# A routed transformer block on one core: expert order by load, two early tiles, and weight loads that start without waiting for the first gather

## The chip, the cores and the metric

The kernel is one program on one core of one Trainium2 chip. The metric is its time on the device in microseconds. Five engines take part, each with its own instruction stream: PE (TensorE, matmuls), VectorE (DVE), ScalarE (ACT), GpSimd (POOL) and SyncE (SP, which only issues transfers). They meet at semaphores.

## The reference

Three stages follow each other on 2304 tokens of 512 numbers, all in float32:

```python
# 1: attention, 4 batches x 8 heads x 576 positions x 64, causal by blocks of 64
scores = where(block_i >= block_j, scale * q @ k.T, -1e9)
x = softmax(scores) @ v                      # then [2304, 512]
# 2: a dense layer, w_in [512, 2048], w_out [2048, 512]
h = x @ w_in
x = (h - tanh(h)) @ w_out
# 3: experts, E = 8, w1 [8, 512, 1024], w2 [8, 1024, 512]
do_compute = x @ w_skip > 0
xc = x[do_compute]
logits = xc @ w_gate
e_idx = argmax(logits, axis=1)
gate_w = softmax(logits)[e_idx]
for e in range(E):
    mask = e_idx == e
    y[mask] = gate_w[mask] * (relu(xc[mask] @ w1[e]) @ w2[e])
out = x; out[do_compute] = xc + y
```

Which tokens go to which expert depends on the data, so the number of tiles of the third stage is known only on the chip, after the second stage.

## The kernel before

Every float32 product is made of three matmuls on a rounded high part and a rest (`hi*hi`, `hi*lo`, `lo*hi`), in `three` (L1096 to L1100). So every operand is split: ScalarE writes the high part (`high`, L552), VectorE the rest.

*Attention* runs over 16 pairs of heads (L1060 to L1094) and isn't touched.

*The dense layer* works on 8 chunks of 288 tokens (`each_chunk`, L306). In a chunk PE goes through 16 slices f of the hidden width: `hidden(c, f)` makes a slice, ScalarE takes its tanh (L644), VectorE makes `g` and its two parts (L845 to L851), and `output(c, f-2)` adds it into the result. Between the slices of chunk c, PE does the small work for the routing of chunk c-1: `logits` at f = 2, `turn_rows` at f = 3 to 5, `rank` at f = 5. VectorE runs `choose(c-1)` at f = 3 and `place_tokens(c-1)` at f = 6: the best expert of each token, its rank among that expert's tokens by a product with a triangular matrix, and its place in the list of that expert. GpSimd writes the records (token number, gate weight) to those places in HBM with an indirect transfer (`list_tokens`, L476), and SP stores the rows of the chunk to the output (`store_rows`, L366). For the last chunk there is no next chunk to hide this in: logits, choice, ranks, lists and tables follow one after another (L1172 to L1178 on PE, L868 to L903 on VectorE).

*The experts.* VectorE works out tables from the counts (L874 to L903), on one partition: for each tile j of 128 tokens where its records lie (`tab_base`) and which expert it belongs to (`tab_e`), the number of the last tile (`last_of`), which weight halves are converted beside which tile (`tab_halves`), and after how many finished tiles a half may be overwritten (`tab_free`). Every expert counts for at least one tile (L881). A tile passes through these steps:

- GpSimd fetches the records (`fetch_rec`), gathers the rows from the output in HBM into the one buffer `xg` (`fetch`), and copies both into a ring (`keep`). It does so for three tiles before the loop, and for tile j+3 in body j of the loop, ahead of the store of tile j (L533 to L546).
- PE transposes `xg` (`turn_xe`), makes the first product (24 matmuls in two groups of 12, `first_product`; the kind `we,xe_hi` comes 16 times, `we,xe_lo` 8 times), transposes its result (`turn_he`) and makes the second product (24, `second_product`). In its loop (L1230) body j holds `turn_he(j)`, `first_product(j+1)`, `turn_xe(j+2)`, `second_product(j)`.
- ScalarE copies each result out of PSUM (`out_xe`, `out_he`, `out_ht`), VectorE makes the rests (`low_xe`, `low_ht`) and the result `y_rows` (`finish`, L924), and GpSimd scatters it to the output (`store`, L520).

An expert's weights are two halves of 2 MB, w1 and w2; half h = 2e is w1 of expert e and h = 2e+1 its w2. SP loads each half in four pieces, two in flight, into `w_half`, which holds two halves (`load_half`, L379). ScalarE and VectorE convert a half into one of four slots of `we` (`high_half`, L627; `low_half`, L859), so half h takes the slot of h-4, and the load of half h takes the raw buffer of h-2 once that is converted (`w_split`). ScalarE converts halves between `out_ht(j)` and `out_he(j+1)`, as `tab_halves` says, and before one it waits until the second products of the expert two before are done (`y_done` against `tab_free`, L631). The first expert's halves are loaded during the last chunk of the dense layer (L393), half 0 is converted at its end (L654, ahead of the copies of the chunk's result in L658) and half 1 after the last rows (L667). The loads of the second expert's weights start when the rows of the last chunk are stored and the first gather has landed (L396, L397).

Of the kernel before, what the change touches and what calls it, by code (L numbers as in the profile page):

```python
# [16 lines left out]
F32 = mybir.dt.float32  # L17
# [7 lines left out]
P = 128  # L25


def routed_transformer_block(
# [29 lines left out]
    NTAB = MAXT + NE + 3  # L58
    SLOTS = NE * TOK
# [112 lines left out]
    tile_j = sb("tile_j", [1, NTAB, NE], F32)  # L172
    upto = sb("upto", [1, NE, NE], F32)
# [28 lines left out]
    he_hi = sb("he_hi", [P, F2T, P], F32R)  # L202
    sb = placer(WORK_AT)
    xg = sb("xg", [P, DM], F32)
    x_keep, rec_keep = sb("x_keep", [P, RING, DM], F32), sb("rec_keep", [P, RING, 2], I32)
    rec_ahead = sb("rec_ahead", [P, 2], I32)
    rec_next, rec_now = sb("rec_next", [P, 2], I32), sb("rec_now", [P, 1], I32)
    c_cnt, c_nt, c_end = sb("c_cnt", [1, NE], F32), sb("c_nt", [1, NE], F32), sb("c_end", [1, NE], F32)
    c_gt, c_up = sb("c_gt", [1, NE, MAXT], F32), sb("c_up", [1, NE, NE], F32)
    c_le, c_st = sb("c_le", [1, NTAB, NE], F32), sb("c_st", [1, NTAB, NE], F32)  # L210
    c_e, c_s, c_b = sb("c_e", [1, NTAB], F32), sb("c_s", [1, NTAB], F32), sb("c_b", [1, NTAB], F32)
    tab_base, tab_e = sb("tab_base", [1, NTAB], I32), sb("tab_e", [1, NTAB], I32)
    c_h = sb("c_h", [1, NTAB], F32)
    last_of = sb("last_of", [1, 1], I32)

    tab_halves = sb("tab_halves", [1, NTAB], I32)

    tab_free = sb("tab_free", [1, NE, 2], I32)
    xe_hi, xe_lo = sb("xe_hi", [P, KC, P], F32R), sb("xe_lo", [P, KC, P], F32R)
    y_rows = sb("y_rows", [P, DM], F32)  # L220
    he_lo = sb("he_lo", [P, F2T, P], F32R)
# [12 lines left out]
    with ctx:  # L234
# [48 lines left out]
        counted, tab_ready = sem("counted"), sem("tab_ready")  # L283
        w_piece = [sem("w_piece0"), sem("w_piece1")]
# [45 lines left out]
        def _(sp):  # L330
# [48 lines left out]
            def load_half(e, half):  # L379
                h = 2 * e + half  # L380
# [13 lines left out]
            load_half(0, 0)  # L394
            load_half(0, 1)
            store_rows(NCH - 1)  # L396
            sp.wait_ge(xg_in, 16)  # L397
            with sp.Fori(1, NE) as e:
                for half in range(2):
                    wait_apart(sp, w_split, 2 * e - 1 + half)  # L400
                    load_half(e, half)

        @block.gpsimd
        def _(pool):
# [80 lines left out]

            with pool.Fori(0, NCH - 1) as c:
                list_tokens(c)
            pool.wait_ge(g_used, FT * NCH)
# [6 lines left out]
            pool.wait_ge(tab_ready, 1)  # L495
# [23 lines left out]

            def store(j):  # L520
                pool.tensor_copy(rec_now[:], rec_keep[:, bass.ds(j % RING, 1), 0]).then_inc(rec_at_hand, 1)
                wait_apart(pool, rec_at_hand, j + 1)
                wait_apart(pool, y_ready, j + 2)
                pool.indirect_dma_start(
                    out=out, out_offset=bass.IndirectOffsetOnAxis(ap=rec_now[:].bitcast(U32), axis=0),
                    in_=y_rows[:], in_offset=None, bounds_check=TOK - 1, oob_is_err=False,
                ).then_inc(y_out, 16)
                wait_apart(pool, y_out, 16 * j + 16)
                pool.sem_inc(y_free, 1)
# [3 lines left out]
            for j in range(3):  # L533
                if j > 0:
                    pool.wait_ge(xe_turned, j)
                    pool.wait_ge(kept, j)
                fetch(j)
                keep(j)
            last_tile = number(pool, last_of[0:1, 0:1], MAXT + NE - 2)
            with pool.Fori(0, last_tile) as j:  # L540
                wait_apart(pool, xe_turned, j + 3)
                wait_apart(pool, kept, j + 3)
                fetch(j + 3)
                keep(j + 3)
                store(j)
# [4 lines left out]
        def _(act):  # L550
# [75 lines left out]

            def high_half(h, free=None):  # L627

                wait_apart(act, w_ready, h + 1)
                if free is not None:  # L630
                    wait_apart(act, y_done, number(act, free, NTAB))  # L631
                for i in range(PIECES):
                    cols = slice(PW * i, PW * i + PW)
                    high(we[:, bass.ds(h % 4, 1), 0, cols].rearrange("p o n -> p (o n)"),
# [628 lines left out]
```

## Time and profile before

| | |
|---|---|
| time, median of 3 runs | 899.46 us (898.41 to 899.86) |
| the profiled execution | 899.37 us, its span 897.6 us |
| mean granted clock of TensorE | 0.967 |
| PE busy | 840.5 us, 94% |
| PEld (weight load) busy | 720.1 us, 80% |
| VectorE busy | 479.8 us, 53% |
| ScalarE busy | 328.9 us, 37% |
| GpSimd busy | 258.4 us, 29% |
| transfers | 66.77 MB, 74 GB/s over the span |

The span is the stretch of the profile from the first to the last instruction of the core; the time of an execution is 1.8 us more here. A "busy" share is an average over three very different stages. The granted clock says at what share of its full rate TensorE was allowed to run in a stretch: 1.00 is 2.4 GHz, 0.50 is 1.2 GHz. A row of the timeline or of a group names the line, the engine, the operation, what it writes and reads, how often it comes, and in brackets how long the engine was idle before it and what ended that.

### The profile page before, as it was taken

What the parts mean: (1) busy time and instruction counts of PE and PEld (TensorE: products, weight loads), DVE (VectorE), ACT (ScalarE), POOL (GpSimd) and SP (SyncE); (2) the same over time, 40 slices, a digit from 0 to 9 for tenths busy, and PEclk for the clock granted to TensorE, in tenths of its full rate; (3) what the DMA queues carried; (4) which work ended last, traced back from release to release, by engine and by line L of the source; (5) the groups of instructions that cost most, each with busy time, mean ns of one, the idle gap of its engine ahead of it and who ended that gap; (6) DMA issues with size and microseconds to landing.
All of it is one profiled execution on the core that took longest, in us unless ns stands there. A gap on an engine that the chain in (4) does not pass through costs nothing.

```text
span 897.6 us, 18924 instructions
## 1 busy us (share of the span) xinstructions
PE 840.5 (94%) x6038; PEld 720.1 (80%) x6039; DVE 479.8 (53%) x1224; ACT 328.9 (37%) x852; POOL 258.4 (29%) x329
## 2 busy tenths in 40 slices
PE   6999999979999999999999999999749779999993
PEld 3555555549999999999999999999637658888882
DVE  4788888866544443444444445444623565556161
ACT  3777777741121211212112121221414555545250
POOL 4777777768301000010100101001122313233331
PEclk9999999999999999999999999999759989999998
DMA  8244444314100000000000000006033655665100
GB/s 174 60 103 103 101 102 104 77 49 111 44 1 28 0 26 0 9 18 0 26 0 18 9 0 26 1 20 196 28 119 106 210 190 201 215 215 193 61 23 8
DMA packets 83194, 66.77 MB, mean 74 GB/s; under 512 B 63163, under 2 KB 63163, under 8 KB 83153
## 3 DMA queue, kind: packets, MB, share of 16 engines
q1 hardware_dynamic: 77824, 60.56, 23.8%
q0 software_dynamic: 4144, 5.38, 1.8%
q8 instruction: 25, 0.41, 0.2%
q10 hardware_dynamic: 1184, 0.30, 0.2%
q14 instruction: 17, 0.13, 0.0%
HBM read 60.86 MB, written 9.08 MB: 78 GB/s over the span
## 4 chain that ended last, share of the span: by engine, by line
PE 91%; DVE 2%; DMA 1%; issue 1%; ACT 1%; POOL 1%; ACTq 0%; POOLq 0%; DVEq 0%; SPq 0%
PE psum L1099 66%; PE psum L1007 6%; PE psum L1029 6%; PE psum L978 5%; PE psum L963 2%; PE psum L1135 2%; PE psum L1209 1%; PE psum L1143 1%; PE psum L1186 1%; ACT we L552 1%; DVE neg_max L729 1%; DMA q_rows<-in_q_dram 1%; DVE x_lo L777 0%; DMA lists<-rec,slot_i 0%; POOL probs L455 0%
## 5 line engine op out<-in xcount | busy, mean ns | idle before, releaser
L644 ACT ACTIVATE tanh_h<-psum 128x288 f32<-128x288 f32 x128 | 52.5, 410 | 312.9 <-PE psum L1099 312.9
L1099 PE MATMUL psum<-x_hi,wi_hi 128*128 128x288 f32 x512 | 155.0, 303 | 2.8 <-ACT x_hi L552 1.6
L1099 PE MATMUL psum<-x_lo,wi_hi 128*128 128x288 f32 x512 | 152.2, 297 | 0.0
L1099 PE MATMUL psum<-x_hi,wi_lo 128*128 128x288 f32 x512 | 151.9, 297 | 0.0
L1099 PE MATMUL psum<-g_hi,wo_hi 128*128 128x288 f32 x512 | 150.8, 295 | 0.0
L1099 PE MATMUL psum<-g_hi,wo_lo 128*128 128x288 f32 x512 | 150.8, 294 | 0.0
L1099 PE MATMUL psum<-g_lo,wo_hi 128*128 128x288 f32 x512 | 150.7, 294 | 0.0
L845 DVE TENSOR_TENSOR g<-psum,tanh_h 128x288 f32<-128x288 f32 x128 | 58.4, 456 | 145.5 <-ACT tanh_h L644 143.8
L479 POOL DMA_INDIRECT lists<-rec,slot_i x24 | 23.3, 972 | 366.6 <-DVE slot_i L834 316.3
L455 POOL TENSOR_SCALAR probs<-probs,row_inv 128x384 f32<-128x384 f32 (+2 forms) x96 | 97.8, 1028 | 59.4 <-DVE row_inv L736 59.4
L1099 PEld LDWEIGHTS psum<-x_hi,wi_hi 128*128 128x128 f32 x512 | 97.1, 190 | 3.6 <-issue 3.5
L865 DVE TENSOR_TENSOR we<-w_half,we (+1 forms) x128 | 78.9, 688 | 34.5 <-ACT we L552 34.5
L1099 PEld LDWEIGHTS psum<-x_hi,wi_lo 128*128 128x128 f32 x512 | 97.3, 190 | 0.0
L1099 PEld LDWEIGHTS psum<-x_lo,wi_hi 128*128 128x128 f32 x512 | 97.3, 190 | 0.0
L1099 PEld LDWEIGHTS psum<-g_hi,wo_lo 128*128 128x128 f32 x512 | 96.2, 188 | 0.0
L1099 PEld LDWEIGHTS psum<-g_lo,wo_hi 128*128 128x128 f32 x512 | 96.1, 188 | 0.0
L1099 PEld LDWEIGHTS psum<-g_hi,wo_hi 128*128 128x128 f32 x512 | 96.1, 188 | 0.0
L1099 PE MATMUL psum<-we,xe_hi 128*128 x256 | 85.6, 417 | 2.7 <-DVE xe_lo L910 2.7
L849 DVE CAST g_hi<-g 128x288 fp32r<-128x288 f32 x128 | 44.5, 348 | 80.8 <-PE psum L1099 79.4
L1099 PE MATMUL psum<-we,he_hi 128*128 x256 | 81.0, 397 | 1.9 <-DVE he_lo L917 1.9
L569 ACT ACTIVATE probs<-psum,neg_max 128x576 f32<-128x576 f32 (+2 forms) x144 | 74.5, 526 | 21.5 <-DVE neg_max L729 18.6
L552 ACT ACTIVATE we<-w_half (+1 forms) x128 | 68.4, 618 | 34.0 <-issue 22.1
(136 smaller groups left out, 1338.1 us busy)
## 6 DMA issues: line engine op xcount, KB each, us to landing
w_half<-in_moe_w_dram SPq DMA_DIRECT2D x64, 512.0 KB
q_rows<-in_q_dram SPq DMA_DIRECT2D x32, 144.0 KB, 3.0
out_dram<-x_rows SPq DMA_DIRECT2D x24, 192.0 KB, 2.1
k_rows<-in_k_dram SPq DMA_DIRECT2D x30, 144.0 KB, 3.2
v_rows<-in_v_dram SPq DMA_DIRECT2D x32, 128.0 KB, 2.3
w_raw<-in_moe_w_in_dram SPq DMA_DIRECT2D x16, 256.0 KB, 3.5
w_raw<-in_moe_w_out_dram SPq DMA_DIRECT2D x16, 256.0 KB, 2.5
v_rows<-in_v_dram SPq DMA_DIRECT2D x32, 16.0 KB, 2.2
```

The lines of the kernel that those rows point to most:

```text
L455: pool.tensor_scalar(p, p, row_inv[:, j, m:m + 1], None, ALU.mult).then_inc(short_normed, 1)
L479: pool.indirect_dma_start(out=lists, out_offset=bass.IndirectOffsetOnAxis(ap=slot_i[:, t:t + 1].bitcast(U32), axis=0), in_=rec[:, t, :], i ...
L552: return act.activation(dst, src, ACT.Copy)
L569: act.activation(probs[:, PROB_AT[i]:PROB_AT[i] + BLK * (i + 1)], scores(i), ACT.Exp, bias=neg_max[:, i:i + 1], accum_out=row_sum[:, j, m: ...
L644: act.activation(tanh_h[:, f % 2, :], h_ps[:, f % 2, 0:CH], ACT.Tanh).then_inc(tanh_done, 1)
L845: dve.tensor_tensor(g[:, f % 2, :], h_ps[:, f % 2, 0:CH], tanh_h[:, f % 2, :], ALU.subtract).then_inc(g_done, 1)
L849: dve.tensor_copy(g_hi[:, f % 2, :], g[:, f % 2, :]).then_inc(g_hi_done, 1)
L865: ins = dve.tensor_tensor(lo, w_half[:, bass.ds(h % 2, 1), cols].rearrange("p o n -> p (o n)"), hi, ALU.subtract)
L978: last = pe.transpose(bank[0:width, P * m:P * m + P], probs[:, at:at + width], ident[:] if i == STEPS[j][0] else swap[:])
L1007: mm = pe.matmul(scores(i)[BLK * g:BLK * g + BLK, lo:hi], qt[own, u % 2, BLK * i:BLK * i + BLK], kt[own, u % 2, lo:hi], start=True, stop=T ...
L1029: mm = pe.matmul(dst[own, :], v_rows[0:k, u % 2, c, own], pt[0:k, u % 2, at:at + step * (n - 1) + 1:step, own], start=first, stop=last, sk ...
L1099: mm = pe.matmul(dst, w, m, start=(first and n == 0), stop=(last and n == 2), skip_group_check=True)
```

## The change

The experts are worked in an order of their own: the one with most tokens in the first seven chunks first, then the others by number, and those with no token in them last. The order is made in the last chunk: PE counts at f = 8, VectorE orders the experts after f = 9 and the tiles after f = 11, on one partition. Two tiles of the first expert ("early" tiles, from tokens of the first seven chunks only) are gathered by GpSimd before the last chunk ends, and PE, ScalarE and VectorE work on them between the steps of the last chunk's routing. What is gathered later has the number j as before, and all tiles together the number k = j + 2. `tab_e` becomes `tab_p`, the position in the order. An expert without tokens gets no tile. The wait before a first half (w1) is converted is now for first products (`he_done` against `tab_through`), and only the one before a second half for second products. SP loads the first expert's weights once the order is known (`order_ready`), and goes on to the second expert's once the last chunk's rows are stored; the wait for the first gather is gone.

```diff
@@ SP
-            sp.wait_ge(xc_lo, KC * NCH)
-            load_half(0, 0)
-            load_half(0, 1)
+            sp.wait_ge(xc_lo, KC * NCH)
+            sp.wait_ge(order_ready, 1)
+            first = number(sp, order[0:1, 0:1], NE - 1)
+            load_half(0, 0, first)
+            load_half(0, 1, first)
             store_rows(NCH - 1)
-            sp.wait_ge(xg_in, 16)
-            with sp.Fori(1, NE) as e:
+            with sp.Fori(1, NE) as p:
+                e = number(sp, order[0:1, bass.ds(p, 1)], NE - 1)
                 for half in range(2):
-                    wait_apart(sp, w_split, 2 * e - 1 + half)
-                    load_half(e, half)
+                    wait_apart(sp, w_split, 2 * p - 1 + half)
+                    load_half(p, half, e)
@@ GpSimd
+            pool.wait_ge(raw_used, 2 * PAIRS)
+            pool.memset(xg_early[:], 0.0).then_inc(early_zero, 1)
             with pool.Fori(0, NCH - 1) as c:
                 list_tokens(c)
+            pool.wait_ge(early_zero, 1)
+            pool.wait_ge(rows_stored, 16 * NR * (NCH - 1))
+            pool.wait_ge(order_ready, 1)
+            for i in range(EARLY):
+                at = number(pool, early_base[0:1, i:i + 1], SPARE)
+                pool.dma_start(rec_early[:, i, :], ...).then_inc(early_in, 16)
+            pool.wait_ge(early_in, 16 * EARLY)
+            for i in range(EARLY):
+                pool.indirect_dma_start(out=xg_early[:, i, :], in_=out[0:TOK - CH], ...).then_inc(early_xg, 16)
...
-            pool.wait_ge(tab_ready, 1)
+            pool.wait_ge(base_ready, 1)
...
             pool.sem_inc(y_free, 1)
             fetch_rec(0)
-            for j in range(3):
-                ...
+            fetch(0)
+            keep(0)
+            for i in range(EARLY):
+                fetch_next(i + 1)
+                put(i, rec_early[:, i, 0:1])
+            pool.wait_ge(tab_ready, 1)
             with pool.Fori(0, last_tile) as j:
-                ...
+                fetch_next(j + 3)
                 store(j)
@@ ScalarE
+                    wait_apart(act, he_done, number(act, free(tab_through), 2 * NTAB))
+                    wait_apart(act, y_done, number(act, free(tab_free), NTAB))
...
+            out_xe(0)
+            act.wait_ge(w_ready, 2)
+            high_pieces(1, range(0, 4))
             act.wait_ge(shifted, NCH)
             act.activation(r_exp[:], r_d[:], ACT.Exp).then_inc(gate_exp, 1)
-            for t in range(NR):
-                rows(NCH - 1, t)
-            high_half(1)
+            rows(NCH - 1, 0)
+            high_pieces(1, range(4, PIECES))
+            out_he(0, (0,))
+            rows(NCH - 1, 1)
+            out_he(0, (1,))
+            out_xe(1)
+            rows(NCH - 1, 2)
+            out_ht(0)
+            out_he(1)
+            out_ht(1)
+            out_xe(2)
             act.wait_ge(tab_ready, 1)
@@ VectorE
+                    if f == 9 and last:
+                        order_experts()
+                    if f == 11 and last:
+                        order_tiles()
...
+            low_half(0)
+            low_xe(0)
+            low_half(1, range(0, 1))
+            choose(NCH - 1)
+            low_half(1, range(1, 2))
+            dve.wait_ge(counted, 1)
+            place_tokens(NCH - 1)
+            bases(then)
+            low_xe(1)
+            low_ht(0)
+            low_half(1, range(2, PIECES))
+            tables(then)
+            finish_early(0)
+            low_ht(1)
+            low_xe(2)
...
@@ PE
+            pe.sem_inc(y_done, 1)
+            turn_early(0)
+            logits(NCH - 1)
+            turn_rows(NCH - 1, 0)
+            first_product(0, 0, (0,))
+            rank(NCH - 1)
+            count(r_sofar[:, NR, :], counted)
+            turn_rows(NCH - 1, 1)
+            first_product(0, 0, (1,))
+            turn_early(1)
+            turn_rows(NCH - 1, 2)
+            turn_he(0)
+            first_product(1, 0)
+            second_product(0, 0)
+            turn_he(1)
+            turn_gathered(0)
+            pe.wait_ge(tab_ready, 1)
+            first_product(2, place(0))
+            turn_gathered(1)
+            second_product(1, 0)
             with pe.Fori(0, last_tile) as j:
-                turn_he(j)
-                first_product(j + 1)
-                turn_xe(j + 2)
-                second_product(j)
-            turn_he(last_tile)
-            second_product(last_tile)
+                turn_he(j + 2)
+                first_product(j + 3, place(j + 1))
+                turn_gathered(j + 2)
+                second_product(j + 2, place(j))
+            turn_he(last_tile + 2)
+            second_product(last_tile + 2, place(last_tile))
```

`order_experts` has 11 operations on one row of eight to 64 numbers; `order_tiles` has 18, 16 of them ahead of `order_ready`. `bases` is the part of the old tables that gives `tab_base`, in 14 operations; `tables` gives the rest, in 14 more, later. `fetch_next(j)` waits for the transposes of the tile before and then does `fetch(j)` and `keep(j)`; `put` is the scatter of a result and the wait for its landing. Last, some buffers of the expert stage lie in another order in SBUF.

## Rows read from the trace of the kernel before

**Rows 1.** The page, costliest groups: operation and count, busy us, mean ns, idle before.

```profile
L1099 PE MATMUL psum<-we,xe_hi 128*128 x256 | 85.6, 417 | 2.7 <-DVE xe_lo L910 2.7
```

**Rows 2.** Busy time by stretch: length, PE, PEld, DVE, ACT, POOL, clock, DMA share, GB/s.

```profile
640.00:660.00 20.00, 6.00 (x31) 4.66 (x30) 13.02 (x52) 6.15 (x12) 5.17 (x7) 0.50 0.11 30
...
710.00:720.00 10.00, 4.47 (x19) 3.29 (x18) 6.72 (x11) 6.91 (x13) 3.56 (x5) 0.74 0.72 235
```

**Rows 3.** Chain of waits in the gap: start us, us, what.

```profile
638.72 3.24 PE psum L1135 x24
...
644.07 0.52 PE psum L1150 x2
...
646.30 0.08 DVE slot_i L834
...
649.72 3.48 DMA lists<-rec,slot_i
...
658.37 3.41 DMA xg<-out_dram,rec_next
...
664.62 8.46 PE psum L1099 x24
```

**Rows 4.** Issue of weight loads on SP's queue, timeline: start us, us, operation.

```profile
607.38 17.81 SPq L388 DMA_DIRECT2D w_half<-in_moe_w_dram  x8
...
662.15 10.21 SPq L388 DMA_DIRECT2D w_half<-in_moe_w_dram  x5
...
719.41 0.34 SPq L388 DMA_DIRECT2D w_half<-in_moe_w_dram  x1
...
729.00 0.90 SPq L388 DMA_DIRECT2D w_half<-in_moe_w_dram  x2
```

**Rows 5.** Timeline of VectorE and ScalarE, last chunk and tables.

```profile
621.82 0.46 DVE L851 TENSOR_TENSOR g_lo<-g,g_hi 128x288 fp32r<-128x288 f32 x1
...
632.95 4.28 ACT L552 ACTIVATE we<-w_half 128x512 fp32r<-128x512 f32 x8
...
649.97 0.17 DVE L892 TENSOR_SCALAR tab_base<-c_b 1x29 int32<-1x29 f32 x1
```

**Rows 6.** Chain of waits through the expert loop.

```profile
686.97 0.88 PE psum L1209 x8
...
719.39 6.83 PE psum L1099 x24
...
764.82 0.88 PE psum L1209 x8
...
765.70 5.60 PE psum L1099 x24
...
876.90 0.45 PE psum L1209 x4
```

**Rows 7.** Timeline of ScalarE, conversions of weight halves.

```profile
712.27 4.27 ACT L552 ACTIVATE we<-w_half  x8 [5.15 <-PE psum L1099]
...
721.57 4.28 ACT L552 ACTIVATE we<-w_half  x8 [1.90 <-issue]
```

**Rows 8.** Timeline of GpSimd, gathers, copies and stores.

```profile
701.45 1.05 POOL L524 DMA_INDIRECT out_dram<-y_rows,rec_now  x1 [2.22 <-DVE y_rows L931]
...
707.55 1.26 POOL L504 COPY rec_next<-rec_ahead 128x2 int32<-128x2 int32 x1 [5.05 <-DMA out_dram<-y_rows,rec_now]
...
709.73 1.05 POOL L506 DMA_INDIRECT xg<-out_dram,rec_next  x1 [0.92 <-POOL rec_next L504]
...
715.24 0.58 POOL L517 COPY rec_keep<-rec_next 128x2 int32 x1 [3.86 <-DMA xg<-out_dram,rec_next]
...
781.48 1.04 POOL L524 DMA_INDIRECT out_dram<-y_rows,rec_now  x1 [1.10 <-issue]
...
830.44 0.18 POOL L517 COPY rec_keep<-rec_next 128x2 int32 x1 [3.79 <-DMA xg<-out_dram,rec_next]
...
832.40 1.04 POOL L524 DMA_INDIRECT out_dram<-y_rows,rec_now  x1 [1.10 <-issue]
```

More of the change, by code:

```diff
@@ L375, in _, with load_half @@
                 store_rows(c)
-            def load_half(e, half):
-                h = 2 * e + half
+            def load_half(p, half, e):
+                h = 2 * p + half
                 src = w2_e if half else w1_e
@@ L630, in high_half @@
                 if free is not None:
[L631 to L634, printed above, removed]
-                         w_half[:, bass.ds(h % 2, 1), cols].rearrange("p o n -> p (o n)")).then_inc(w_hi, 1)
+                    wait_apart(act, he_done, number(act, free(tab_through), 2 * NTAB))
+                    wait_apart(act, y_done, number(act, free(tab_free), NTAB))
+                high_pieces(h, range(PIECES))
             split_x(0)
@@ L1152, in rank, with count @@
                           skip_group_check=True).then_inc(ranked, 1)
+            def count(sofar, done):
+                pe.matmul(route_ps[0:RT, 96:96 + NE], ones[:], sofar, start=True, stop=True, skip_group_check=True).then_inc(done, 1)
             def chunk(c, first, last):
@@ L1165, in chunk @@
                             rank(c - 1)
+                        if f == 8 and last:
+                            pe.wait_ge(rec_ready, c)
+                            count(r_sofar[:, 0, :], counted_early)
                 output(c, FT - 2, first)
@@ L1171, in _, with turn_xe, turn_early, turn_gathered @@
             each_chunk(pe, chunk)
-            logits(NCH - 1)
-            turn_rows(NCH - 1, 0)
-            rank(NCH - 1)
-            pe.matmul(route_ps[0:RT, 96:96 + NE], ones[:], r_sofar[:, NR, :], start=True, stop=True,
-                      skip_group_check=True).then_inc(counted, 1)
-            for t in range(1, NR):
-                turn_rows(NCH - 1, t)
-            def turn_xe(j):
-                pe.wait_ge(xg_in, 16 * j + 16)
-                if not (isinstance(j, int) and j == 0):
-                    pe.wait_ge(xe_low, j)
-                for kk in range(KC):
-                    last = pe.transpose(xe_ps[:, P * kk:P * kk + P], xg[:, P * kk:P * kk + P], ident[:])
-                last.then_inc(xe_turned, 1)
+            def turn_xe(k, rows):
+                if not (isinstance(k, int) and k == 0):
+                    pe.wait_ge(xe_low, k)
+                for kk in range(KC):
+                    last = pe.transpose(xe_ps[:, P * kk:P * kk + P], rows[:, P * kk:P * kk + P], ident[:])
+                last.then_inc(xe_turned, 1)
+            def turn_early(i):
+                pe.wait_ge(early_xg, 16 * EARLY)
+                turn_xe(i, xg_early[:, i, :])
+            def turn_gathered(j):
+                pe.wait_ge(xg_in, 16 * j + 16)
+                turn_xe(j + EARLY, xg)
             def weights(h, part, at):
                 return we[:, bass.ds(h % 4, 1), part, at:at + 512].rearrange("p o n -> p (o n)")
-            def first_product(j):
-                h = 2 * number(pe, tab_e[0:1, bass.ds(j, 1)], NE - 1)
+            def place(j):
+                return number(pe, tab_p[0:1, bass.ds(j, 1)], NE - 1)
+            def first_product(k, p, parts=(0, 1)):
+                h = 2 * p
                 pe.wait_ge(w_split, h + 1)
-                pe.wait_ge(xe_low, j + 1)
-                for n in range(2):
+                pe.wait_ge(xe_low, k + 1)
+                for n in parts:
                     for kk in range(KC):
```

267 lines of the change are left out of this document (168 added, 99 removed).

## The prediction

> **What bounds the kernel now.** I read the page first: PE is busy for 94% of the span, and the chain that ended last lies on PE for 91%. Matmul time is therefore the currency, and the change can gain in two ways only: fewer matmuls, or fewer stretches in which PE stands. The costliest groups give the number of matmuls. The gated experts use 16 matmuls of the kind `we,xe_hi` for a tile of 128 rows, and there are 256 of them, so the kernel computes 16 tiles [rows 1]. The busy time by stretch then shows where PE stands: in 640 to 660 it works 6.0 of 20 us and the granted clock is 0.50 (the 1.2 GHz level), and in 710 to 720 it works 4.5 of 10 [rows 2]; 730 to 740 looks the same. The chain of waits in order of time explains the first gap [rows 3]: after the last chunk ScalarE copies its result (from 637.3 on), PE makes the logits (638.72 to 641.96) and the ranks (644.07), VectorE places the tokens (slots at 646.38), GpSimd scatters the lists (landed at 653.20) and gathers the first rows (658.37, landed at 661.78), and only at 664.62 does the first expert product start. It takes 8.46 us. From there one tile costs 12.45 us: nine loop bodies lie between 764.82 and the epilogue at 876.90, (876.90-764.82)/9, with 5.60 us for a product of 24 matmuls at full clock [rows 6]. Between 686.97 and 876.90 there are 14 bodies, 174.3 us of work in 189.9, so 15.6 us are stalls. The timeline of ScalarE tells whose: the conversion of an expert's first weight half waits 5.15 us for PE's second product of two experts before, because both share a slot of `we` [rows 7]; the same comes once more, 20 us later.
>
> **The number of tiles.** The routing of the reference's own inputs, counted by expert, is 269, 0, 3, 131, 211, 176, 405, 69 tokens. The old table gives every expert at least one tile: 3+1+1+2+2+2+4+1 = 16, as the trace has it. The new one has no such minimum and puts the empty expert last: 15 tiles. Before the last chunk expert 6 has most tokens (365), so it goes first, and both early tiles are full (2x128 is under 365). The order is 6, 0, 2, 3, 4, 5, 7, with 2+2 (early and gathered), 3, 1, 2, 2, 2, 1 tiles. The loop has 12 bodies and an epilogue, against 15 and an epilogue.
>
> **The gap, step by step.** In the last chunk VectorE gets 11 and 18 tiny operations behind f = 9 and f = 11. At about 0.2 us each, as from the ranks to the slots [rows 3], that is 2.3 and 3.6 us; g of the next f comes up to 2.4 us late, but PE asks for it 4.8 us after the hidden product, so I take nothing for PE. If that cover were gone the price is the 2.4 us. The count (two small matmuls) is 0.3 us.
> *Weights of the first expert.* They now wait for the order. `g_lo` of f = 11 ends at 622.28 [rows 5], 16 steps make 625.5, and reading the number on SP about 0.9 (no row shows it; GpSimd's chain has such reads between 653.2 and 658.4, and no cost and 2 us are the bounds). So the first load is issued at 626.4, where it was 607.38 [rows 4]. A half of 2 MB takes 9.6 us from issue to the issue behind it (719.41 to 729.00 [rows 4]), and the early gathers of 0.5 MB run beside the first one: 11 us. Half 0 is there at 637.5, half 1 at 647.3.
> *ScalarE* was at the conversion at 632.95, for 4.28 us [rows 5]; now it waits until 637.5, and the copies of the last chunk come at 641.8 for 637.3: +4.5 us, on the path. Logits then run 643.2 to 646.4 (3.24 us as in [rows 3]).
> *VectorE* now converts one piece of half 1 before it chooses, and ScalarE waits for half 1 before the exponential. So choosing starts at 648.7, not at 642.0, and the one-hot counts are ready 2.1 us later, at 650.8.
> *PE* has meanwhile begun the first half of the early product in front of the ranks: 12 matmuls, which at half clock are 5.6 us (the 24 at 664.62 took 8.46 for 5.60, so their first 5.7 us went at half rate [rows 3, 6]). It runs 647.6 to 653.2, so the ranks come at 653.2, 9.1 us later than at 644.07, and the slots, 2.3 us behind them, at 655.5; the lists landed 6.8 us on, at 662.3 [rows 3]. The rows of the last chunk, whose third part waits on PE for the second half of the product and one turn, are stored at about the same time.
> *The gather* was issued 5.2 us after the lists had landed [rows 3]: 667.5. SP, freed from its wait, starts the second expert's load at 662.3, so the fetch of the record and the gather now run beside 2 MB pieces. In this trace the gather alone took 3.4 us from issue to landing, and one beside loads 5.5 (709.73 to 715.24 [rows 8], GpSimd's own copies slowed too). I take 4.5: the rows are there at 672.
> *PE until then*: second half of the product 2.8 (655 to 658), two turns and the transposes of `he` to 660, the first product of tile 1 660.5 to 666.1 (its `xe_lo` waits for the tables of bases on VectorE, 3.8 us as from 646.38 to 650.14 [rows 3, 5]), the second product of tile 0 666.2 to 671.8, transposes to 672.7. This is the work that fills what was a wait of 14 us. Rows at 672 are just in time; `xe_lo` of tile 2 follows VectorE's work for tile 1 and lets PE on at 675. First product, turn and second product of tile 1 are 11.9 us. The loop starts at 687 to 688; I take 688. Before, 14 bodies came from 686.97 on; now 12 come from there.
>
> **What the freed load is worth.** With its wait it would start near 672, and have both halves there at 692. ScalarE needs half 2 at about 691.5 and half 3 at 704. So the loads stand within a microsecond of being early enough even with the wait: the edit itself is worth 0 to 1 us, and costs the gather about 1 us.
> The Trainium skill, "DMA: Bandwidth & Descriptors", section "Issuing engines are not separate DMA queues", says that DMAs of all engines end on the same 16 DMA engines and interleave there; that speaks against the edit, and the 3.4 against 5.5 us above agree with it. By it alone the time would be 1 to 2 us above one with the wait.
>
> **The loop.** 12 bodies are 149.4 us. Stalls: (1) the waits for `we` of 5.15 us and its like go, since first halves now wait for first products only. Only one expert in the middle has a single tile (the third), and there the load is what is late. Body 3 starts at 725.4; half 4 is converted in it 9.5 us on (1.6 for `he`, 1.9 of register reads, 4.3, and VectorE's last subtractions 1.7), and only then is half 6 loaded: 734.9, there at 744.7. Body 4 (737.8) converts half 5 first, then half 6, with such reads ahead of each (1.90 in [rows 7], now one more), to about 751.5; `he`, `xe_hi` and `xe_lo` follow in 2.8 us, as from the conversion's end at 716.54 to the product at 719.39 [rows 6, 7]. PE would have started the product at 751.1: stall 3.2 us. Its bounds are 0 (half 6 arrives early) and the 5.5 us in which PE stood in 710 to 720 [rows 2], with 2 more for a cold clock.
> (2) *GpSimd's chain.* It fetches, keeps and stores one tile after another, and under loads it runs at its limit: from the store at 781.48 to that at 832.40 four rounds took 50.9 us, 12.7 each [rows 8], above PE's 12.45. Before, it had prefetched three tiles ahead of any store; now it stores early tiles between the fetches, and the rows of the fourth gathered tile come at 704 to 705, when PE asks at 706. So it has 1 us to spare, loses 0.3 us in each of 12 rounds, and I take 2.5 us; bounds 0, and 40 (12 rounds of 15.8, under C).
>
> **Sum.** 688 + 149.4 + 3.2 + 2.5 = 843.1 for the epilogue. From it to the end of the span were 897.6-876.90 = 20.7 us [rows 6] and stay: 863.8. The profiled execution took 899.37, 1.8 above its span, and the median of the runs is 899.46, so the two are on one scale: 865.6 us. Against before, in bodies: one tile dropped is 12.4, one more tile drawn into the gap 12.4, and 9.9 less of stalls, with the loop's start 1 us later: about 33.8.
>
> **Rivals.** *A, PE stays slow in the gap.* The clock was 0.50 in 640 to 660 [rows 2] and came back only after 5.7 us of the product at 664.62. Between 653 and 672 PE has short work and small waits. Against it: 17 of these 19 us are busy. If the products up to 666 stay at 1.2 GHz, 2.8+5.6 us are added, partly beside the gather: +6, 872. All five half products and wholes up to 688 slow would be +25, 890.
> The Trainium skill, "TensorE: Matmul & The Clock Gate", section "HAM oscillation — how this bites in real kernels", describes kernels in which short bursts between waits keep the array slow again and again; it names no case like this, and by it this rival's 872 would be the time.
> *B, GpSimd becomes the bound*: every second round as slow as 15.8, so 14.2 in the mean, +21 for the 2.5 in the sum, 884. *C, the same chain at its worst*: the round from the store at 701.45 to the rows at 715.24 took 13.8, and 2.0 more lead to the next store (830.44 to 832.40): 15.8; 17.1 with copies as slow as 1.26 us at 707.55 [rows 8]. Twelve rounds of 17.1 are +56 for the 2.5: 919, slower than before. It decides from 15.7 us a round on. For it: VectorE's subtractions, which slow GpSimd's copies, are denser per tile. Against: no four rounds in a row exceeded 12.8.
> *D, it goes better*: half 1 comes sooner, so the ranks come at 650, and neither stall shows: 857. *E, the change does not do what it says*: an early tile is a spare one or the sixteenth stays: 12.4 more, 878.
>
> **How the numbers follow.** Forecast 0.50, A 0.17, B 0.09, C 0.03, D 0.15, E 0.04, and 0.02 for a gain eaten by something unseen. The time is the forecast's, 865.6, with 859 to 872 as its own range. The range takes in D, A and E, and leaves out B, C and the unseen: 856 to 880. A measurement here tells 0.2%, 1.8 us, from no change. Faster: all but C and the unseen, 0.95; same 0.01; slower 0.04.
>
> **What would show it.** 240 matmuls `we,xe_hi` in place of 256. The first load of an expert's weights at 626; the logits at 643; the ranks at 653; gather landed at 672; body 0 of the loop at 688; bodies 12.45 us apart but for one gap of 3 us before the fifth body's end. Wrong: ranks before 650 or after 657, a loop start after 692, gaps before PE's turn of gathered rows that GpSimd ends, or a granted clock of 0.5 beyond 660.

## The result, and the profile after

The changed kernel takes 867.72 us in the median of four runs (867.2 to 869.01), against 899.66 us before (898.41 to 900.51): a ratio of 0.9648, with a 95% interval of 0.9631 to 0.9665. The forecast was 865.6, in a range of 856 to 880. On the chip of the first experiments the same kernel took 867.66, ratio 0.9658 (0.9645 to 0.9672); the experiments are compared with that run.

The page of the changed kernel, busy time of PE and the group that counts tiles (columns as in [rows 1]):

```profile
PE 824.1 (95%) x5980; PEld 708.5 (82%) x5981; DVE 470.1 (54%) x1238; ACT 317.0 (37%) x831; POOL 253.2 (29%) x315
...
L1230 PE MATMUL psum<-we,xe_hi 128*128 (+1 forms) x240 | 79.4, 413 | 3.5 <-DVE xe_lo L1018 3.5
```

There are 240 matmuls of the kind where [rows 1] has 256: 15 tiles. Next the busy time by stretch, for [rows 2]:

```profile
640.00:650.00 10.00, 7.68 (x39) 6.94 (x40) 4.96 (x12) 5.41 (x13) 0.00 (x0) 0.66 0.61 212
...
660.00:670.00 10.00, 10.00 (x48) 8.24 (x48) 5.57 (x20) 1.31 (x3) 1.10 (x3) 1.00 0.47 157
670.00:680.00 10.00, 4.53 (x14) 3.27 (x13) 2.18 (x4) 1.57 (x3) 3.86 (x7) 0.67 0.70 225
...
750.00:760.00 10.00, 6.43 (x24) 4.68 (x23) 7.77 (x12) 6.80 (x13) 4.27 (x6) 0.77 0.66 210
```

PE now works in the gap, at half clock until about 649.5 (0.66 in the mean of 640 to 650) and at full clock from 650 on. Two holes are left, one in 670 to 680 and one in 750 to 760, and in both the granted clock falls below 1.00. The chain of waits in order of time (start us, us, what), for [rows 3] and [rows 6], says what stands in them:

```profile
632.59 4.40 DMA w_half<-in_moe_w_dram
...
648.01 0.64 ACT we L590
...
653.55 0.08 DVE slot_i L886
...
657.22 4.91 DMA lists<-rec,slot_i
...
663.76 4.61 DMA rec_ahead<-lists
...
669.68 4.35 DMA xg<-out_dram,rec_next
674.08 1.13 PE psum L1315 x4
...
676.87 7.32 PE psum L1230 x24
...
690.19 0.87 PE psum L1349 x8
...
727.30 0.45 PE psum L1349 x4
...
737.53 0.35 SPq L399
...
743.65 4.62 DMA w_half<-in_moe_w_dram
...
757.22 8.03 PE psum L1230 x24
...
845.43 0.45 PE psum L1349 x4
```

Up to 648 the chain is the load of the first expert's weights, which is new. Then come the routing's scatter (landed at 662.13), the fetch of the record (4.61 us) and the gather (4.35 us; 3.41 before). PE's turn of the rows comes at 674.08, the next product runs 7.32 us where 5.48 is the rule, and the loop starts at 690.19. The second hole ends with a product of 8.03 us at 757.22. The chain goes back from it to the load of half 6, from 737.53 to 748.3; but ScalarE was at half 5 until 748.01 (its row stands below, at the stall), so the load held it up by 0.3 us only. What makes the hole is that halves 5 and 6 are converted in one body. A body takes 12.37 us ((727.30-690.19)/3).

### The profile page after: what moved, and what is told of

Read it like the earlier page. It is cut to its first block, busy times and chain, and to the rows that moved or that the text cites. A ratio compares the mean times of both kernels' runs of the same rounds, so it can differ in the third digit from the quotient of the medians.

```text
span 865.5 us, 18529 instructions
## 1 busy us (share of the span) xinstructions
PE 824.1 (95%) x5980; PEld 708.5 (82%) x5981; DVE 470.1 (54%) x1238; ACT 317.0 (37%) x831; POOL 253.2 (29%) x315
## 4 chain that ended last, share of the span: by engine, by line
PE 85%; DMA 6%; DVE 3%; issue 2%; ACT 1%; POOL 1%; ACTq 1%; SPq 0%; DVEq 0%; POOLq 0%
PE psum L1230 61%; PE psum L1138 6%; PE psum L1160 6%; PE psum L1109 6%; DMA w_half<-in_moe_w_dram 3%; PE psum L1094 2%; PE psum L1266 2%; PE psum L1274 1%; PE psum L1349 1%; PE psum L1315 1%; ACT we L590 1%; DMA lists<-rec,slot_i 1%; DVE neg_max L781 1%; DMA q_rows<-in_q_dram 1%; DMA rec_ahead<-lists 1%
## 5 line engine op out<-in xcount | busy, mean ns | idle before, releaser
L975 DVE TENSOR_TENSOR we<-w_half,we (+1 forms) x112 | 69.2, 688 | 39.9 <-ACT we L590 39.9
L1230 PE MATMUL psum<-we,xe_hi 128*128 (+1 forms) x240 | 79.4, 413 | 3.5 <-DVE xe_lo L1018 3.5
L1230 PE MATMUL psum<-we,he_hi 128*128 (+1 forms) x240 | 76.2, 399 | 1.9 <-DVE he_lo L1025 1.9
L590 ACT ACTIVATE we<-w_half (+1 forms) x112 | 60.0, 618 | 40.8 <-PE psum L1230 25.5
```

Source lines behind the costliest of these rows:

```text
L590: return act.activation(dst, src, ACT.Copy)
L975: ins = dve.tensor_tensor(lo, w_half[:, bass.ds(h % 2, 1), cols].rearrange("p o n -> p (o n)"), hi, ALU.subtract)
L1230: mm = pe.matmul(dst, w, m, start=(first and n == 0), stop=(last and n == 2), skip_group_check=True)
```

## The experiments

All times are medians, with the ratio to the kernel before on the same chip. The experiments ran on three chips, on which the kernel before took 898.58, 898.10 and 899.59 us; where a difference of medians crosses chips, the ratios give the same to within about 1 us.

### The edit of the title: does the free load cost or gain?

Theory 1 says that the loads collide with the small transfers that the first gathered tile needs; the prediction had sized the edit at nothing. First the wait put back:

```diff
             store_rows(NCH - 1)
+            sp.wait_ge(xg_in, 16)
             with sp.Fori(1, NE) as p:
```

> The changed kernel once more, for the chip that the other kernels of this group run on. It is to take 866 to 869 us, with the ratio to the kernel before at 0.964 to 0.966, a stall of 6.8 us before the product of the first tile of the fourth expert (757.2 in its profile) and the record fetch at 663.8 taking 4 to 5 us.

> The changed kernel, but SP waits for the first gather of rows again before it loads the second expert's weights: the one edit that the title names, undone. Theory 1 (the free load collides: record fetch 4.6 us for 2.0, gather 4.35 for 3.4, then PE idles 3.8 us and runs its next product at half rate): rows land at 670.5 for 674.0, PE's first product of tile 2 starts at 672.8 for 676.9 and takes 5.5 for 7.3 us, so 5.9 us less, 861.8 us. Half 2 is there at 680 and half 3 at 690, before ScalarE asks at 689 and 701, so nothing is given back. Theory 2 (the prediction's: the edit is worth 0 to 1 us and costs the gather 1): 867 to 868, no change. Rival: the loads come too late and every conversion in the first bodies waits: slower, 870 or more.

The changed kernel once more: 867.66 us, as expected, with the record fetch issued at 664.76 and landed 4.26 us later. The slow product before the fourth expert is there too, at 757.78, but takes 6.31 us and not 8.03, and the stalls of the loop come to 5.2 us and not 6.8 (844.26-690.65-148.4).

With the wait put back: 862.88 us, 0.9602 (0.9589 to 0.9615), 4.8 us less than without the wait. GpSimd's timeline of the changed kernel first, then of this one (start us, us, what, and in brackets the idle time before and what ended it):

```profile
668.56 0.18 POOL L536 COPY rec_next<-rec_ahead 128x2 int32<-128x2 int32 x1 [4.20 <-DMA rec_ahead<-lists]
...
674.20 0.18 POOL L549 COPY rec_keep<-rec_next 128x2 int32<-128x2 int32 x1 [2.87 <-DMA xg<-out_dram,rec_next]
```

```profile
663.51 0.60 POOL L532 DMA_DIRECT2D rec_ahead<-lists  x1 [5.86 <-issue]
665.84 0.18 POOL L537 COPY rec_next<-rec_ahead 128x2 int32<-128x2 int32 x1 [1.72 <-DMA rec_ahead<-lists]
666.95 1.06 POOL L539 DMA_INDIRECT xg<-out_dram,rec_next  x1 [0.94 <-POOL rec_next L537]
...
670.64 0.60 POOL L551 COPY x_keep<-xg 128x512 f32<-128x512 f32 x1
```

The chain of waits at the record fetch, of the kernel before and then of this one, with this one's first gathered product:

```profile
655.08 1.96 DMA rec_ahead<-lists
```

```profile
663.51 2.14 DMA rec_ahead<-lists
...
672.73 7.37 PE psum L1231 x24
```

The record fetch lands 2.1 us after its issue and is copied 2.3 us after it (663.51 to 665.84), where the changed kernel has 4.6 and 4.8 (663.76 to 668.56), and the gather 3.6, with the copy of 670.64 directly behind a first short one, where it took 4.5 (669.68 to 674.20). PE's first gathered product starts at 672.73, 4.1 us earlier. That it takes 7.37 us all the same is what the expectation had wrong: PE still waits 0.6 us for rows and 1.7 for `xe_lo`, and the granted clock fell in the profiled execution (0.81 in the mean of 675 to 680). No conversion waits for a load before the fourth expert's, so nothing is given back. Theory 1 holds, with 5.9 us sized 1.1 too high.

Which of the two transfers suffers? Here SP waits for the record only (`sp.wait_ge(rec_in, 16)` in the same place).

> The changed kernel, but SP waits only until the first record (1 KB of token numbers) is fetched before it loads the second expert's weights. Theory 1a (the fetch of 128 records of 8 bytes is what suffers, the gather of 2 KB rows little): record fetch back to 2.0 us, gather at 4.3, rows at 671.4, about 5 us less in all, 863. Theory 1b (the gather suffers as much): rows at 673, 866. Theory 2 (collisions worth under 1 us): 867 to 868.

Measured: 865.71 us, 0.9634 (0.9621 to 0.9647), 2.0 us less, as theory 1b had it, though the interval just touches that of the changed kernel. GpSimd's timeline, from the slowest of its runs (867.86):

```profile
666.86 0.60 POOL L532 DMA_DIRECT2D rec_ahead<-lists  x1 [6.68 <-issue]
669.12 0.18 POOL L537 COPY rec_next<-rec_ahead 128x2 int32<-128x2 int32 x1 [1.66 <-DMA rec_ahead<-lists]
670.24 1.06 POOL L539 DMA_INDIRECT xg<-out_dram,rec_next  x1 [0.94 <-POOL rec_next L537]
...
675.86 0.60 POOL L551 COPY x_keep<-xg 128x512 f32<-128x512 f32 x1
```

The record fetch is short again, and now the gather, from 670.24 to the copy before 675.86, has the loads' first pieces beside it and takes over 5 us. Either transfer suffers; in these two kernels the larger delay is that of the one that meets the start of the load.

The same edit alone, in the kernel before:

```diff
             store_rows(NCH - 1)
-            sp.wait_ge(xg_in, 16)
             with sp.Fori(1, NE) as e:
```

> The kernel before with the one edit of the title alone: SP loads the second expert's weights without waiting for the first gather. If the collision theory holds, the loads start at 651 for 662, the lists' scatter, record fetch and gather run beside them, rows land 3.5 to 5 us later than at 661.8, and nothing is won, since the stalls of this kernel are waits for slots of the converted weights and not for loads: 902 to 905. The prediction's sizing of the same edit (costs the gather 1, is worth 0 to 1): 898 to 900.

Measured: 902.17 us, 1.0041 (1.0026 to 1.0057): 4.1 us slower than its kernel before (3.7 by the ratio), as theory 1 says and against the 898 to 900 of the prediction's sizing.

The loads on SP's queue, GpSimd's timeline, and the first product in the chain of waits of this kernel:

```profile
653.43 64.55 SPq L388 DMA_DIRECT2D w_half<-in_moe_w_dram  x16
```

```profile
655.34 0.60 POOL L498 DMA_DIRECT2D rec_ahead<-lists  x1 [4.62 <-issue]
659.65 0.18 POOL L503 COPY rec_next<-rec_ahead 128x2 int32<-128x2 int32 x1 [3.71 <-DMA rec_ahead<-lists]
...
665.26 0.18 POOL L516 COPY rec_keep<-rec_next 128x2 int32<-128x2 int32 x1 [2.80 <-DMA xg<-out_dram,rec_next]
```

```profile
667.94 8.33 PE psum L1098 x24
```

The record fetch issued at 655.34 is over at 659.65; in the kernel before it was issued at 655.08 and the gather already at 658.37 [rows 3]. The first product starts at 667.94 for 664.62.

### The stall before the fourth expert

```diff
-                then(dve.tensor_tensor(tab_halves[:, 1:NTAB], c_h[:, 0:NTAB - 1], c_b[:, 1:NTAB], ALU.max))
+                then(dve.tensor_tensor(c_b[:, 1:NTAB], c_h[:, 0:NTAB - 1], c_b[:, 1:NTAB], ALU.max))
+                then(dve.scalar_tensor_tensor(tab_halves[:, 1:NTAB], tile_j[:, 1:NTAB, 0], 1.0, c_b[:, 1:NTAB], ALU.add, ALU.max))
```

> The changed kernel, but with tables that convert one weight half in every loop body from the first on: half 4 in body 2, 5 in body 3 and 6 in body 4, where the changed kernel has none in body 2, half 4 in body 3 and halves 5 and 6 in body 4. It is right for these inputs only. Theory 3 (the stall of 6.8 us at 752 to 757 is the load of half 6, which can't start before half 4 is converted): half 6 is then loaded from 725 to 735, the stall goes, 6.8 us less, 861 us. Rival (the GpSimd chain of gathers and stores stands right behind it at 12.7 us a round under loads): only 2 to 4 us less, 864 to 866, with PE waiting for gathered rows.

Measured: 862.34 us, 0.9601 (0.9587 to 0.9614), 5.3 us less, where theory 3 had 6.8; 5.2 is also what the stall comes to in the second profile of the changed kernel. The tables are right for these inputs only. ScalarE's conversions of weight halves, first in the changed kernel, then in this one:

```profile
706.64 4.28 ACT L590 ACTIVATE we<-w_half  x8 [2.52 <-PE psum L1230]
...
731.38 4.28 ACT L590 ACTIVATE we<-w_half  x8 [2.52 <-PE psum L1230]
743.73 4.28 ACT L590 ACTIVATE we<-w_half  x8 [2.51 <-PE psum L1230]
750.08 4.27 ACT L590 ACTIVATE we<-w_half  x8 [2.07 <-issue]
```

```profile
707.43 4.28 ACT L590 ACTIVATE we<-w_half  x8 [2.51 <-PE psum L1231]
...
719.79 4.28 ACT L590 ACTIVATE we<-w_half  x8 [2.53 <-PE psum L1231]
...
732.13 4.28 ACT L590 ACTIVATE we<-w_half  x8 [2.51 <-PE psum L1231]
```

The changed kernel converts nothing between 711 and 731, although half 4 was loaded by 712.7, when SP issued the next; so half 6 can't be loaded before 737.5, and halves 5 and 6 are both converted in body 4, at 743.73 and 750.08. Here half 4 is converted at 719.79. The experiment moves the load and the conversions together. The trace of the changed kernel tells them apart: half 6 had landed at 748.3 and half 5 was done at 748.01, so the load was late by 0.3 us, and the rest is the second conversion in one body. Theory 3, by which the load is the cause, has the right place, and the tables cure the stall, but the cause is another. With one half in each body no product is slow between the loop's start and its end. PE never waits for gathered rows in the loop, although GpSimd's rounds take 12.6 us here (eleven from the store at 706.00 to that at 844.78): that rival falls.

Both edits together:

> Both: SP waits for the first gather, and one weight half is converted in every body (right for these inputs only). If the two costs are separate (4.8 us for the collision, 5.3 to 6 us for the stall before the fourth expert), they add: 857 to 858 us. If a stall removed early only uncovers the next one (GpSimd's chain or a load that now comes late), less is gained than the sum: 859 to 862.

Measured: 857.87 us, 0.9550 (0.9536 to 0.9564). From 867.66 that is 9.8 us, for 4.8+5.3 = 10.1 separately: the two costs add, as expected.

### The waits for slots, and the dropped tile

```diff
-                    wait_apart(act, he_done, number(act, free(tab_through), 2 * NTAB))
                     wait_apart(act, y_done, number(act, free(tab_free), NTAB))
...
-                then(dve.tensor_scalar(tab_free[:, 2:NE, 1], c_end[:, 0:NE - 2], 1.0 + EARLY, None, ALU.add))
+                for half in range(2):
+                    then(dve.tensor_scalar(tab_free[:, 2:NE, half], c_end[:, 0:NE - 2], 1.0 + EARLY, None, ALU.add))
```

> The changed kernel, but a first weight half again waits for second products, not first ones, before it overwrites its slot (the wait of the kernel before). The prediction says that the stalls of 5.15 and 6.7 us for such slots went because of the new wait. By the new order alone (largest expert first, one single-tile expert in the middle) only half 6 could meet it: it would start at the end of body 4, 752.1 for 750.1, so 2 us: 870. If the new wait was what removed both stalls: 875 to 880.

Measured: 871.29 us, 0.9687 (0.9672 to 0.9703). Against the ratio of the changed kernel, 0.9658, that is 2.6 us more (the intervals touch at 0.9672), where the expectation for the new order alone had 2. Half 6 in ScalarE's timeline:

```profile
753.81 4.27 ACT L590 ACTIVATE we<-w_half  x8 [5.07 <-PE psum L1230]
```

This conversion waits 5.07 us for PE as those of [rows 7] did, and starts 3.7 us later than at 750.08, of which 1.4 are a later start of this execution's loop. The other wait of the kernel before doesn't come back. So one of the two waits went without the new rule, with the new order and the dropped tile, which no run separates. The other would stand before half 6; under the new rule it is gone, and what is left there is the second conversion in one body. The rule is worth the 2.6 us.

```diff
                 then(dve.tensor_reduce(c_nt[:], c_gt[:], AX_X, ALU.add))
+                then(dve.tensor_scalar(c_nt[:], c_nt[:], 1.0, None, ALU.max))
```

> The changed kernel, but with at least one tile for every expert, as before: the empty expert gets a tile of nobody's rows at the end. The prediction's term: one body more, 12.4 us, 880. Rival: the expert with 69 tokens and the empty one are then two single tiles in a row, whose weight halves come one load apart, and a second stall like that of the fourth expert's comes on top: 884 to 888. Rival: the dropped tile was hidden, no change: 868.

Measured: 885.31 us, 0.9858 (0.9843 to 0.9873): 17.7 us more than 867.66. That is the body, 12.4, and a second stall: ScalarE converts halves 13 and 14 in one body, and `turn_he` waits for it. Half 14 follows half 13 after 1.38 us of register reads, so no load is late here, and PE stands all the same: two conversions in a body are enough for a stall. This is the rival of the expectation, 884 to 888. The second of these conversions in ScalarE's timeline, and the two slow products in the chain of waits:

```profile
843.83 4.27 ACT L590 ACTIVATE we<-w_half  x8 [1.38 <-issue]
```

```profile
758.13 8.11 PE psum L1231 x24
...
850.61 6.35 PE psum L1231 x24
```

### The start of the gap

```diff
-            sp.wait_ge(order_ready, 1)
-            first = number(sp, order[0:1, 0:1], NE - 1)
-            load_half(0, 0, first)
-            load_half(0, 1, first)
+            load_half(0, 0, 6)
+            load_half(0, 1, 6)
+            sp.wait_ge(order_ready, 1)
```

> The changed kernel, but the first expert's weights are loaded without waiting for the order, with its number written in (right for these inputs only): the load starts at 607 and not at 626.7. The prediction says that this wait puts 4.5 us on the copies of the last chunk and 6.7 us on choosing. Then the logits start at 638.8 for 643.0, the ranks come at about 647 for 651.4, and everything behind is 4.3 us earlier: 863.4. Rival: the gap is set by the work on the early tiles or by the collision of record fetch and loads, and it gains under 2 us: 866 to 868.

Measured: 861.55 us, 0.9590 (0.9566 to 0.9615), 6.1 us less. Logits and ranks in PE's timeline:

```profile
639.30 2.27 PE L1265 MATMUL psum<-w_route,x_t 128*96 128x9 f32 x24
...
646.18 0.27 PE L1280 MATMUL psum<-r_one,before 96*96 96x24 f32 x2
```

The logits start at 639.30 and take 2.27 us; in the changed kernel they start at 642.98 and take 4.01, at half clock. The ranks are at 646.18 for 651.36. So waiting for the order puts the logits 3.7 us later (predicted 4.5) and the ranks 5.2; the difference is about the 1.7 us that the logits lose at half clock. The loads of the second expert still start beside the record fetch here, and the gain comes all the same, so the collision doesn't hide it.

All three edits:

> All three together: the first expert's weights loaded from 607 on with its number written in, the loads of the second expert's behind the first gather, one half converted in every body (right for these inputs only). If the three costs are separate: 857.9 less 6.1, 852. If the start was worth that much only because it hid the collision: 854 to 856.

Measured: 850.43 us, 0.9463 (0.9448 to 0.9478), the fastest kernel of the study, though one for these inputs only. From 867.66 it is 17.2 us, for 4.8+5.3+6.1 = 16.2: the costs are separate, as expected. Of its parts the wait for the gather is the one that is right for any input; what it is worth was measured on these alone.

Last, choosing and ranking ahead of half 1 and of the first product, once with the order awaited and once with all three edits:

```diff
@@ PE
-            first_product(0, 0, (0,))
             rank(NCH - 1)
             count(r_sofar[:, NR, :], counted)
+            first_product(0, 0, (0,))
@@ VectorE
-            low_half(1, range(0, 1))
             choose(NCH - 1)
-            low_half(1, range(1, 2))
...
@@ ScalarE
-            act.wait_ge(w_ready, 2)
-            high_pieces(1, range(0, 4))
             act.wait_ge(shifted, NCH)
...
             rows(NCH - 1, 0)
-            high_pieces(1, range(4, PIECES))
+            act.wait_ge(w_ready, 2)
+            high_pieces(1, range(0, PIECES))
```

> The kernel that waits for the gather and converts a half in every body, and now also chooses, exponentiates and ranks ahead of any piece of half 1 and ahead of the first product (right for these inputs only, by its tables). If the routing's chain is what bounds the gap, the ranks come at 649.4 for 651.4 and the time is 2 us less, 855.5 to 856. If PE's work on the early tiles bounds it once the collision is gone (PE waited only 0.6 to 1.0 us for rows then), the product starts 2 us later and nothing is won: 857 to 859.

> As the one with all three, and with choosing and ranking ahead of half 1 and of the first product. With half 1 there at 629 nothing holds the choice any more, so only the rank's place in PE's queue is left: 0 to 1 us either way, 851 to 853. If the routing's chain still bounds the gap, the ranks are 2 us earlier and so is the end: 850.

Measured, with the order awaited: 858.87 us, 0.9547 (0.9530 to 0.9565), the same as without the reordering (0.9550), as the second case of its expectation had it. In its profile the ranks come at 649.72 and not at 652.47, and PE no longer waits for gathered rows, but its first gathered product starts at 676.98 and not at 674.78: the work on the early tiles bounds the gap then. With all three edits: 854.51 us, 0.9492 (0.9472 to 0.9511), 2.6 us (by the ratios) to 4.1 us (by the medians) slower than 850.43, which neither case of its expectation had; the two intervals overlap by a little. The stretch 645 to 650 (length, PE, PEld, DVE, ACT, POOL, clock, DMA share, GB/s) and the first 12 early matmuls in the chain of waits, first with all three edits, then with the reordering too:

```profile
645.00:650.00 5.00, 4.95 (x32) 4.15 (x30) 4.41 (x22) 2.52 (x6) 2.31 (x3) 1.00 0.16 43
```

```profile
641.75 2.77 PE psum L1231 x12
```

```profile
645.00:650.00 5.00, 5.00 (x14) 3.94 (x14) 4.17 (x21) 2.29 (x5) 2.06 (x3) 0.50 0.00 0
```

```profile
645.21 5.32 PE psum L1228 x12
```

PE now waits 1.6 us for the one-hot counts between the logits and the ranks, the granted clock falls to 0.50, and the 12 matmuls behind take 5.32 us where they took 2.77. In the profile of the kernel with all three edits the clock stays at 1.00 through all of the gap. These two profiles are the fastest run of the one (847.4) and the slowest of the other (856.2), so their difference is larger than that of the medians, and that the clock explains the medians too was not shown.

## Why the prediction was right, and which terms were off

Its sum was 688 + 149.4 + 3.2 + 2.5 + 20.7 = 863.8 us of span. The trace has 690.2 + 148.4 + 6.8 + 0 + 20.1 = 865.5. In the second profile of the same kernel, of 865.9, the stall is 5.2 and the end 21.6, so these two terms move by 1.5 us from one execution to the next.

- *The number of tiles* was right, and is measured: the kernel with the sixteenth tile is slower by that body and by one stall more. Two tiles moved ahead of the loop are right too: 12 bodies from 690.19, where 14 came from 686.97 [rows 6].
- *The first expert's load* was at 626.73 (predicted 626.4), the conversions at 637.48 (637.5) and 648.01 (647.3). That the wait for the order is on the path is shown by its removal.
- *The ranks* came at 651.36, not 653.2. The step that failed is that the first 12 early matmuls run at half clock: they took 3.8 us, not 5.6. PE had been at work without a gap since 642.98, and the granted clock was back at 1.00 at about 649.5. VectorE's counts were ready at 651.32 (predicted 650.8), so the matmuls held the ranks up no longer. Rival A didn't come in the gap: the granted clock is 1.00 from 650 on and in 660 to 670, in the rows above. The prediction named a granted clock of 0.50 beyond 660 as a sign of being wrong, and this sign did show, in 674 to 680 and again in 757 to 762: not from short work in the gap, but behind the two holes, of 3.8 and 2.9 us.
  The Trainium skill, "TensorE: Matmul & The Clock Gate", section "HAM oscillation — how this bites in real kernels", by which rival A would have come, describes no case like this gap. Its bursts between waits are found in the two holes: the granted clock fell to 0.50 in both.
- *The lists* landed at 662.13, predicted 662.3: the 1.9 us won before went mostly to a slower scatter (the last took 4.91 us to land, for 3.48 [rows 3]). The freed loads are not its cause: with the wait put back it took 5.15. The last part of the rows' store is issued 0.2 us before it (656.98), where the kernel before has 1.1 us between them (648.61 and 649.72); whether that is the cause was not tested.
- *The collision* was sized too low, and this is the one term that touches the title's edit. I took 1 us on the gather and nothing on the record fetch, though I named both; they took 0.9 and 2.7 us more. So the term that failed is the record fetch: from the landing of the lists to the issue of the gather I had 5.2 us, and it was 7.5. The rows landed at 674.0 and not at 672, PE stood 3.8 us, and its clock fell, so the product behind took 7.3 us and the loop starts at 690.2. "The edit itself is worth 0 to 1 us, and costs the gather about 1 us" is wrong in its size: it costs 4.8 us here (the wait put back) and 4.1 in the kernel before (the wait taken away). Its worth is indeed nothing: with the wait, the first two conversions in the loop still follow PE's `he`, 2.6 us behind the copies of it, as without. The Trainium skill, "DMA: Bandwidth & Descriptors", section "Issuing engines are not separate DMA queues", which I set against the edit, pointed the right way. These runs agree with it, at 4.8 and 4.1 us and not the 1 to 2 that I gave it.
- *The fourth expert's stall* was in the right place, but at twice the size: 6.8 us for 3.2. Of the 3.6 too little, 2.5 are the product at 757.22, which ran in part at half clock; I had that in the bounds only. In the other profile of this kernel they are 0.8. The other 1.1 is a longer hole. I wrote that the load is what is late there. It was late by 0.3 us: half 6 was issued at 737.5 and landed at 748.3, but ScalarE was at half 5 until 748.01. What my own steps added up, half 5 and then half 6 in body 4, is the cause.
- *The waits for slots*: I said that they go because first halves now wait for first products. By the experiment one of the two goes without the new rule, with the order and the dropped tile, and the new rule is worth 2.6 us on the other.
- *GpSimd's chain*: nothing for 2.5 us. No wait for rows shows in the loop, with or without the stall that would have hidden it. With one half in each body a round took 12.6 us against a body of 12.37, and the slack was enough for 12 bodies.

So the right total owes something to luck, in errors that cancel: +3.6 at the fourth expert and +2.2 at the loop's start against -2.5, -1.0 and -0.6 elsewhere.

## What to carry to other kernels

Before you move a transfer earlier, ask what runs beside it then: a 2 MB load started "for free" beside the two small transfers that a pipeline's first tile waits for cost 4 to 5 us in two different kernels, and in the changed kernel ScalarE turned to its weights only 31 us after the load had begun (663.14 and 694.57). Where PE stands behind a conversion, count the conversions that the tables put into one body, even when the chain of waits points at a load: with one in each body the time was 5.3 us less. And moving the routing ahead of the filling work of a gap won nothing, and lost about 3 us in the fastest version: let an engine work through a wait, not stand in it.

## What was not expected of the hardware

- A fetch of 1 KB in records of 8 bytes takes 2.0 to 2.1 us alone and 4.1 to 4.9 us beside the first pieces of a 2 MB load; a gather of 256 KB 3.4 to 3.5 and 4.1 to 5.3. The small one loses more, in proportion.
- The granted clock fell at waits of a microsecond or two with short work between them, but not always. In the kernel that waits for the gather, PE waited 0.6 us for rows and 1.7 for `xe_lo`, and the product behind took 7.37 us; in the one that also converts a half per body it waited 1.0 and 1.7, and the product took 5.71. The two kernels do the same up to there, so this is worth 1.7 us from one execution to the next. Single profiles can't settle differences of this size; the medians and their intervals can.
- A hole in PE's work cost more than its idle time, by the clock behind it: before 757.22 PE stood 2.9 us for `he` and 0.7 for `xe_lo`, the transposes between took 0.6 us longer than in the other bodies, and the product 2.5 us longer.
